# Two mixture-of-experts layers on one core: the second layer's first expert as a ninth slot of the first layer

## The chip, the cores and the metric

The kernel runs on one core of one Trainium2 chip. The metric is the device time of one execution in microseconds. PE is TensorE, DVE VectorE, ACT ScalarE, POOL GpSimd, SP SyncE (here only an issuer of DMAs and of waits).

## The reference, cut to what matters

```python
x = attention(q, k, v, i_gate, f_gate, o_gate)      # 3072 tokens x 320
# layer 1: pairs (token, expert) in falling order of logit; each expert takes 384 tokens
logits = x @ moe_w_gate
for idx in argsort(-logits.flatten()):
    tok, e = divmod(idx, 8)
    if assigned[tok] < 0 and counts[e] < 384: assigned[tok] = e; counts[e] += 1
x[assigned == e] = relu(x[assigned == e] @ moe_w1[e]) @ moe_w2[e]      # for each e
# layer 2: each token goes to the expert of its largest logit, without a limit
logits = x @ moe2_w_gate
expert_idx = argmax(logits, axis=1); gate_w = softmax(logits)[expert_idx]
out[mask] = gate_w[mask] * (relu(x[mask] @ moe2_w1[e]) @ moe2_w2[e])   # mask = expert_idx == e
```

w1 of an expert is 320x1024, w2 is 1024x320, all in float32.

## The kernel before, in words

**Products.** Each float32 matrix is split into a high and a low part (float32r). A *first product* (`up_products`, L593) multiplies one of eight pieces f of w1 with the rows of a slot in eight matmuls; ACT writes the high part of the hidden rows (`hidden_high`, L616), DVE the low part (`hidden_low`, L620). A *second product* (L1490 to L1492 in the first layer, `down_products`, L604, in the second) makes one tile of 128 result rows in eight steps of three matmuls; a slot of 384 rows has three tiles. Weights come in one expert ahead: w1 as 1024 KB and two times 256 KB (`load_w1`), w2 as 1280 KB (`load_w2`), each into one buffer that is free again when its low parts are done. High parts are made by ACT (L540, L547), low parts by POOL or DVE (L554 for w1, L560 for w2).

**Layer 1** (`routed_layer`, L635) has eight slots of 384 rows, one for each expert, in the order in which the experts fill up (POOL gathers the rows). Behind a slot's second products its result is kept in SBUF (`keep`), transposed on PE (`result`, L1386), and multiplied with the second layer's gate (`logits_tile`, L1405). DVE then routes it (`route`, L1146 to L1161), computes gates (L1163) and places (`places`, L1174): PE counts ranks (`ranks`, L1427), and POOL scatters each row with its token number and gate to the region of its expert in DRAM, `xs2` (`scatter`, L768). All this for slot e-1 is spread over slot e; DVE routes behind the last low part of slot e. For the last slot, 7, it stands behind its second products, tile by tile (`last_logits`, `last_ranks`), with `busy` matmuls on PE (L1374) that compute nothing.

**Layer 2** (`second_layer`, L1532) is a program block of its own. It begins when all scatters have landed. For each expert there is a first pass over 384 rows (`body(..., first=True)`) and then as many extra blocks of 128 rows as its count needs; the numbers come from `sh.bounds`, which DVE writes at the end of layer 1 (L1300 to L1313). A first pass loads the next expert's rows (SP, `load_rows`, two DMAs of 480 KB and 99 KB), transposes them on PE (L576), splits them on ACT (L582) and DVE (L587, L590); beside it the next weights are split. Every pass also loads the next 128 rows (160 KB and 33 KB) of the same expert and transposes them (`row_tile_r`, L1754), needed or not. Ends of regions are padded by SP (`pad_end`, L623, 322 KB each) and the last tiles by the loads of `xs2`. Results go out by POOL's scatters (L1617, L1622).

**What sets the order.** Every engine runs its own hand-written list in order; waits on semaphores tie the lists. So an instruction behind a wait starts no earlier than that wait ends, also on SP, whose DMAs leave in the order of its list. In `experts` (L1560) SP's list for expert 0 is: rows of expert 1, expert 0's extra rows, seven paddings, w1 of expert 2, then the extra block's next rows (L1576 to L1599); w2 of expert 2 is issued by ACT, after POOL's last low part of w2 of expert 1 (L1663).

Of the kernel before, what the change touches and what calls it, by code (L numbers as in the profile page):

```python
# [14 lines left out]
P = 128  # L15
# [13 lines left out]
NE = 8  # L29
# [605 lines left out]
def routed_layer(nc, a, sh):  # L635

    with ExitStack() as ctx:
# [47 lines left out]
        n_e = sb("n_e", [1, NE])  # L685
        p_last = [p_a, p_b, p_s]
# [15 lines left out]
        scattered = [sem(f"scattered{i}") for i in range(2)]  # L702
        block = ctx.enter_context(nc.Block())

# [30 lines left out]
        def _(sp):  # L735
# [17 lines left out]
            for x in scattered:  # L753
                sp.wait_ge(x, 16 * NT // 2)
            load_rows(sp, raw[:, 0, :, :], sh.xs2[0:CAP, :], sh.first_in)

        @block.gpsimd
        def _(pool):
# [24 lines left out]

            gather(0)
            low_w1(0, range(FT))
            for e in range(NE):
                low_w2(e, range(0, 6))
                if e + 1 < NE:
                    gather(e + 1)
# [3 lines left out]
                if e + 1 < NE:  # L793
                    low_w1(e + 1, range(FT))
            low_w2(NE, range(FT))
            for j in range(CT):
                scatter(NE - 1, [j], NE - 1 + j)
            for x in scattered:
                pool.wait_ge(x, 16 * NT // 2)

        @block.scalar
        def _(act):
# [48 lines left out]
            for j in range(CT):  # L851
                row_tile(0, j)
            for e in range(NE):
                kn = opens(e)
                for f in range(FT):
# [8 lines left out]
                    high_w2(e, (f,))  # L864
                if e + 1 < NE:
                    high_w1(e + 1, range(0, 3))
                    if e:
                        exps(e - 1, slice(0, CT))
                    keep(e, 0)
# [5 lines left out]
                    row_tile(e + 1, 2)  # L875
                    keep(e, 2)
            high_w1(NE, range(FT))
            exps(NE - 2, slice(0, CT))
            keep(NE - 1, 0)
            result(NE - 1, 0)  # L880
            high_w2(NE, range(FT))
            keep(NE - 1, 1)
            exps(NE - 1, slice(0, 1))
            result(NE - 1, 1)
            keep(NE - 1, 2)
            result(NE - 1, 2)
            exps(NE, slice(1, 2))
            exps(NE + 1, slice(2, 3))

        @block.vector  # L890
        def _(dve):
# [282 lines left out]
            def places(e, step, tiles, ranks):  # L1174

                n = tiles.stop - tiles.start
                dve.wait_ge(rank_psum, step + 1)
                V.tensor_tensor(pos[:, tiles, :], ranks.rearrange("p (j e) -> p j e", e=NE),
                                region[:, :].unsqueeze(1).to_broadcast([P, n, NE]), ALU.add)
# [52 lines left out]

            for e in range(NE):
# [14 lines left out]
                low_hidden(e, 3)  # L1248
                if kc:
# [8 lines left out]
                low_hidden(e, 5)  # L1258
                if kc:
                    list_rows(kc)  # L1260
# [9 lines left out]
                if e:  # L1270
# [3 lines left out]
                if e:  # L1274
# [4 lines left out]
                if e + 1 < NE:  # L1279
                    row_tile(e + 1, 0)  # L1280
                if kn:
                    compare_few(kn)
                if e == NE - 1:
                    low_w1(NE, range(FT))
                if e + 1 < NE:
                    row_tile(e + 1, 1)
# [3 lines left out]
                if e + 1 < NE:  # L1290
                    row_tile(e + 1, 2)
                if kn:
                    search(kn)
            for j in range(CT):
                step, tiles, bank_ = NE - 1 + j, slice(j, j + 1), p_last[j]
                route(step, tiles, bank_[:, 0:NE])
                gates(NE - 1, step, tiles)
                places(NE - 1, step, tiles, bank_[:, 32:32 + NE])

            dve.wait_ge(total_psum, 1)  # L1300
# [632 lines left out]
```

## Time and profile before

| | |
|---|---|
| median of 3 runs | 757.42 us (756.3 to 757.8) |
| the profiled execution's own time | 758.32 us |
| its span, first to last instruction | 756.6 us |
| PE busy | 691.5 us (91%) |
| DVE, ACT, POOL busy | 494.3 (65%), 293.1 (39%), 405.4 (54%) us |
| chain that ended last, PE's share on lines | L597 to L609, 1 to 5% of the span each |
| extra blocks of 128 rows in layer 2 | 5 (scatters from `y_r`) |

The profile shows one execution. A PE row gives start and duration of matmuls; the starts of two neighbours give the pace, as matmuls overlap. A bracket at the end of a row is the idle time before it on that engine, and what ended it. Attention lasts to about 193 us, layer 1 to about 500 us, layer 2 to the end.

### The profile page before, as it was taken

Reading aid. Unit: us, or ns where it says so; the run is one execution under the profiler, and the core shown is the slowest. Engines: PE = TensorE matmul, PEld = TensorE weight load, DVE = VectorE, ACT = ScalarE, POOL = GpSimd, SP = SyncE. Lnnn points to the kernel's source line nnn. Section 1 sums busy time; section 2 is a strip of 40 time slices with the busy share of each in tenths; the row PEclk is TensorE's granted clock in tenths of the full one; section 3 lists DMA queues with packets and bytes.
Section 4 is the critical chain, followed back from the end, with each engine's and each line's share of the span. In section 5 each row is a group of like instructions: output and inputs, shape, how many; then the busy total and the mean of one; then the engine's idle time right before and its main releaser. Section 6 shows DMA issues by size and latency. Waiting matters only on the chain. (4 is left out here: it accounts for less than half of the span.)

```text
span 756.6 us, 16703 instructions
## 1 busy us (share of the span) xinstructions
PE 691.5 (91%) x5161; PEld 647.0 (86%) x5161; DVE 494.3 (65%) x1485; ACT 293.1 (39%) x764; POOL 405.4 (54%) x550
## 2 busy tenths in 40 slices
PE   0899999999547999999999999789999999999996
PEld 0799999999426898998999999549999999999996
DVE  5799999999566676867775543736463655546651
ACT  4322223222004554555535546206252544526430
POOL 8787878887107836575766766513241135142351
PEclk9999999999656999999999999789999999999998
DMA  8977667762564333444344543726534066071510
GB/s 275 236 187 198 187 182 186 194 180 66 161 184 143 114 95 118 131 151 134 95 128 120 168 135 110 232 67 231 173 96 146 14 213 215 20 224 50 179 38 21
DMA packets 99643, 109.60 MB, mean 145 GB/s; under 512 B 39053, under 2 KB 83726, under 8 KB 99568
## 3 DMA queue, kind: packets, MB, share of 16 engines
q1 hardware_dynamic: 88384, 84.27, 38.8%
q0 software_dynamic: 4080, 12.61, 5.1%
q10 hardware_dynamic: 7104, 11.80, 4.7%
q8 instruction: 37, 0.61, 0.4%
q14 instruction: 38, 0.31, 0.1%
HBM read 89.45 MB, written 20.02 MB: 145 GB/s over the span
## 5 line engine op out<-in xcount | busy, mean ns | idle before, releaser
L560 POOL TENSOR_TENSOR parts_w2l<-all_w,parts_w2h 128x320 fp32r<-128x320 f32 x128 | 111.5, 894 | 136.9 <-ACT parts_w2h L547 136.5
L620 DVE SCALAR_TENSOR_TENSOR l_hl<-bank,l_hh 128x384 fp32r<-128x384 f32 (+1 forms) x168 | 82.8, 494 | 108.5 <-ACT l_hh L616 107.8
L616 ACT ACTIVATE l_hh<-bank 128x384 fp32r<-128x384 f32 (+1 forms) x168 | 73.7, 439 | 166.3 <-PE bank L601 166.3
L597 PE MATMUL bank<-l_xh,parts_w1h 128*128 128x384 f32 x256 | 91.6, 358 | 3.4 <-DVE l_xh L590 1.6
L598 PE MATMUL bank<-l_xl,parts_w1h 128*128 128x384 f32 x256 | 87.1, 340 | 0.0
L599 PE MATMUL bank<-l_xh,parts_w1l 128*128 128x384 f32 x256 | 86.8, 339 | 0.0
L607 PE MATMUL bank<-parts_w2h,l_hh 128*128 128x320 f32 x232 | 74.6, 321 | 0.0
L608 PE MATMUL bank<-parts_w2l,l_hh 128*128 128x320 f32 x232 | 71.7, 309 | 0.0
L609 PE MATMUL bank<-parts_w2h,l_hl 128*128 128x320 f32 x232 | 71.6, 309 | 0.0
L1490 PE MATMUL bank<-parts_w2h,l_hh 128*128 128x320 f32 x192 | 65.8, 343 | 0.0
L554 POOL TENSOR_TENSOR parts_w1l<-all_w,parts_w1h 128x384 fp32r<-128x384 f32 x64 | 62.1, 1005 | 0.2
L540 ACT ACTIVATE parts_w1h<-all_w 128x384 fp32r<-128x384 f32 x128 | 60.3, 515 | 3.2 <-DMA all_w<-in_moe_w 3.2
L1492 PE MATMUL bank<-parts_w2h,l_hl 128*128 128x320 f32 x192 | 59.7, 311 | 0.0
L1491 PE MATMUL bank<-parts_w2l,l_hh 128*128 128x320 f32 x192 | 59.7, 311 | 0.0
L547 ACT ACTIVATE parts_w2h<-all_w 128x320 fp32r<-128x320 f32 x128 | 54.9, 463 | 0.7 <-DMA all_w<-in_moe_w 0.7
L460 PE MATMUL bank<-att_qD,att_kT 128*128 128x256 f32 x192 | 53.9, 404 | 0.0
L474 PEld LDWEIGHTS bank<-att_v,att_Pm 128*128 128x128 f32 x384 | 50.9, 193 | 2.6
L597 PEld LDWEIGHTS bank<-l_xh,parts_w1h 128*128 128x128 f32 x256 | 48.6, 190 | 4.8 <-issue 3.1
L288 ACT ACTIVATE att_eGl<-bank 128x4 f32<-128x4 f32 x48 | 8.3, 173 | 109.1 <-DVE att_W L361 109.1
L229 POOL TENSOR_TENSOR att_W<-att_mask,att_colT 128x512 f32<-128x512 f32 x48 | 49.8, 1039 | 0.1
L773 POOL DMA_INDIRECT rows<-l_y,l_place_i x24 | 24.0, 998 | 47.7 <-DVE l_place_i L1189 43.5
L598 PEld LDWEIGHTS bank<-l_xl,parts_w1h 128*128 128x128 f32 x256 | 48.7, 190 | 0.0
(255 smaller groups left out, 1811.3 us busy)
## 6 DMA issues: line engine op xcount, KB each, us to landing
all_w<-in_moe_w SPq DMA_DIRECT2D x16, 1024.0 KB, 5.4
all_w<-in_moe_w SPq DMA_DIRECT2D x10, 1280.0 KB, 6.4
all_w<-in_moe_w SPq DMA_DIRECT2D x32, 256.0 KB, 6.5
all_w<-in_moe_w ACTq DMA_DIRECT2D x6, 1280.0 KB, 7.7
att_kT<-in_kT SPq DMA_DIRECT2D x24, 256.0 KB, 2.8
att_qD<-in_qT SPq DMA_DIRECT2D x48, 128.0 KB, 3.1
att_qT<-in_qT SPq DMA_DIRECT2D x24, 256.0 KB, 3.1
rows<-tok_pad SPq DMA_DIRECT2D x8, 483.0 KB, 7.3
```

Source lines behind the costliest of these rows:

```text
L540: nc.scalar.activation(sh.w1h[:, r, :, f], sh.w1[:, :, f], ACT.Copy).then_inc(sh.w1_high, 1)
L554: ops.tensor_tensor(sh.w1l[:, r, :, f], sh.w1[:, :, f], sh.w1h[:, r, :, f].bitcast(FP), ALU.subtract).then_inc(sh.w1_low, 1)
L560: ops.tensor_tensor(sh.w2l[:, r, p, :], sh.w2[:, p, :], sh.w2h[:, r, p, :].bitcast(FP), ALU.subtract).then_inc(sh.w2_low, 1)
L597: T.matmul(dst, sh.w1h[:, r, k, f], xh[:, k, :], start=k == 0, stop=False)
L598: T.matmul(dst, sh.w1h[:, r, k, f], xl[:, k, :], start=False, stop=False)
L599: T.matmul(dst, sh.w1l[:, r, k, f], xh[:, k, :], start=False, stop=False)
L607: T.matmul(dst, hh[:, f, cols], sh.w2h[:, r, f, :], start=f == 0, stop=False)
L608: T.matmul(dst, hh[:, f, cols], sh.w2l[:, r, f, :], start=False, stop=False)
L609: mm = T.matmul(dst, hl[:, f, cols], sh.w2h[:, r, f, :], start=False, stop=f == FT - 1)
L616: return nc.scalar.activation(hh, src, ACT.Relu)
L620: return nc.vector.scalar_tensor_tensor(hl, src, 0.0, hh.bitcast(FP), ALU.max, ALU.subtract)
L1490: T.matmul(dst, hh[:, f, j * P:(j + 1) * P], sh.w2h[:, r, f, :], start=f == 0, stop=False)
```

## The change

The two layers become one program block (`layers`). Slot 8 is the second layer's first pass over expert 0; its rows come from slots 0 to 6 alone. Where slot 7 has rows for expert 0, they are placed from row 384 of its region on, into the extra blocks (`region_last`: the start is moved up by what the first seven slots leave free). In slots 7 and 8 a result's logits come behind the first products 1, 2 and 3, its ranks behind product 5, and DVE routes behind low part 3 and computes gates and places behind low part 5. Row tiles for the next slot are transposed in the third tile of second products there, behind steps 1, 3 and 5 (before: slot 7 had none; elsewhere in the second and third tile; in the second layer's first passes in the first and second). `bounds` are written in slot 8, and every engine waits for them (`bounds_ready`) before its loop over the extra blocks of expert 0 (`blocks_left`). The `busy` matmuls go. The diff, cut to its core:

```diff
 PE, slots 7 and 8
-                    if f in (4, 6, 7) and e:
+                    if f in (4, 6, 7) and 0 < e < NE - 1:
                         logits_tile(e - 1, max(f - 5, 0))
+                    if f in (1, 2, 3) and e == NE - 1:
+                        logits_tile(e - 1, f - 1)
+                    if f == 5 and e == NE - 1:
+                        ranks(e - 1)
+                if e == NE - 1:
+                    totals(e - 1)
...
+                        if e == NE - 1 and j == 2 and f in (1, 3, 5):
+                            row_tile(e + 1, f // 2)
...
+            for f in range(FT):
+                if f == 0:
+                    pe.wait_ge(xT_done, CT * NE + CT)
+                pe.wait_ge(sh.w1_low, FT * NE + f + 1)
...
+                up_products(T, sh, up_bank(NE, f)[:, 0:CAP], 0, f, xh, xl).then_inc(up2_psum, 1)
+                if f < CT:
+                    result(NE - 1, f)
+                if 1 <= f <= CT:
+                    logits_tile(NE - 1, f - 1)
+                if f == 5:
+                    ranks(NE - 1)
+            totals(NE - 1)
+            for j in range(CT):
...
+                    if j == 2 and f in (1, 3, 5):
+                        row_tile2(1, f // 2, 0)
+                    if (j, f) == (2, 7):
+                        row_tile_r(0, 0, True)
+            pe.sem_inc(r_down, 1)
...
+            blocks_left(pe, body)
 SP
+                if s:
+                    sp.wait_ge(bounds_ready, 1)
+                    pad_end(sp, sh, 0, padded_0)
+                sp.wait_ge(scattered[0], 16 * CT * (NE // 2))
+                sp.wait_ge(scattered[1], 16 * CT * (NE // 2 - 1 + s))
...
+                load_rows(sp, raw2, rows2(s), sh.first_in)
+            sp.wait_ge(padded_0, 16)
+            load_rows(sp, raw_r, sh.xs2[CAP:CAP + P, :], r_in)
+            sp.wait_ge(sh.first_in, 2 * RLOAD)
+            for i in range(1, NE):
+                pad_end(sp, sh, i, padded2)
+            sp.wait_ge(sh.w1_low, FT * (NE + 2))
+            load_w1(sp, sh, a["moe2_w1"][2])
 POOL
+            low_w2(NE - 1, range(FT))
+            scatter(NE - 2, range(CT), NE - 2)
             low_w2(NE, range(FT))
-            for j in range(CT):
-                scatter(NE - 1, [j], NE - 1 + j)
...
+            scatter(NE - 1, range(CT), NE - 1)
...
+            first_block(0)
+            blocks_left(pool, body)
 ACT, behind slot 8's first products
+            def next_rows(g, e, first):
+                if first and e + 1 < NE:
+                    for j, pieces in enumerate((range(0, 3), range(3, 6), range(6, FT))):
+                        row_tile2(e + 1, j)
+                        high_w2(NE + e + 1, pieces)
+                act.wait_ge(rT_psum, g + 2)
+                rows_high(nc, xh_r, p_T[1], tile(0)).then_inc(rh_done, 1)
+                if first and e + 2 < NE:
+                    act.wait_ge(sh.w2_low, FT * (NE + e + 2))
+                    load_w2(act, sh, a["moe2_w2"][e + 2])
 DVE, slot 7 (slot 8 alike, without last_starts)
                 low_hidden(e, 3)
+                if e == NE - 1:
+                    route(e - 1, slice(0, CT), p_s[:, 0:CT * NE])
...
                 low_hidden(e, 5)
+                if e == NE - 1:
+                    gates(e - 1, e - 1, slice(0, CT))
+                    places(e - 1, e - 1, slice(0, CT), p_s[:, 32:32 + CT * NE])
...
+                if e == NE - 1:
+                    last_starts()
+                    low_w1(NE, range(FT))
+            block_bounds()
+            low_w1(NE + 1, range(FT))
+            store(0, 0)
+            row_tile2(1, 0)
+            row_tile2(1, 1)
+            store(0, 1)
+            row_tile2(1, 2)
+            tags(1)
+            row_tile_r(0)
+            store(0, 2)
```

In slot 7 ACT makes the high parts of w2 early: four at the end of slot 6, two each behind the first two hidden parts.

## Rows read from the trace of the kernel before

**Rows 1.** Busy time by stretch: stretch, length, PE, PEld, DVE, ACT, POOL, PEclk, DMA share, GB/s
```profile
480.00:490.00 10.00, 4.88 (x22) 3.75 (x21) 7.58 (x21) 1.07 (x4) 5.82 (x7) 0.66 0.90 281
```

**Rows 2.** Timeline of PE at the seam: start, duration, engine, line, operation, tiles, shapes, count
```profile
468.26 0.41 PE L1490 MATMUL bank<-parts_w2h,l_hh 128*128 128x320 f32 x1
...
485.72 0.19 PE L1424 MATMUL bank<-tok_seen,all_ones_b 128*128 128x8 bf16 x1 [5.12 <-DVE l_choice L1161]
...
509.77 0.41 PE L597 MATMUL bank<-l_xh,parts_w1h 128*128 128x384 f32 x1 [0.39 <-DVE l_xh L590]
```

**Rows 3.** Timeline of PE in slot 7's first products
```profile
453.67 0.34 PE L597 MATMUL bank<-l_xh,parts_w1h 128*128 128x384 f32 x1
...
455.07 0.49 PE L1386 MATMUL bank<-all_ident,l_y 128*128 128x128 f32 x3
455.32 0.42 PE L597 MATMUL bank<-l_xh,parts_w1h 128*128 128x384 f32 x1
...
461.63 0.82 PE L1405 MATMUL bank<-all_wg,l_yT 128*128 128x8 f32 x6
462.38 0.44 PE L597 MATMUL bank<-l_xh,parts_w1h 128*128 128x384 f32 x1
```

**Rows 4.** Timeline of DVE: gates and places of slot 6
```profile
472.00 0.18 DVE L1167 TENSOR_REDUCE l_total<-l_ex 128x3 f32<-128x24 f32 x1 [1.58 <-ACT l_ex L844]
...
473.94 0.16 DVE L1189 TENSOR_TENSOR l_place_i<-l_place,tok_one_t 128x3 uint32<-128x3 f32 x1
```

**Rows 5.** Timelines of DVE and POOL where both are at work
```profile
458.45 2.52 POOL L560 TENSOR_TENSOR parts_w2l<-all_w,parts_w2h 128x320 fp32r<-128x320 f32 x3
...
478.24 6.62 DVE L1154 TENSOR_TENSOR l_lg<-l_eq,l_top 128x8 f32<-128x8 f32 x1
478.24 6.59 POOL L560 TENSOR_TENSOR parts_w2l<-all_w,parts_w2h 128x320 fp32r<-128x320 f32 x8
...
523.49 4.52 POOL L560 TENSOR_TENSOR parts_w2l<-all_w,parts_w2h 128x320 fp32r<-128x320 f32 x5 [24.30 <-ACT parts_w2h L547]
524.03 0.74 DVE L554 TENSOR_TENSOR parts_w1l<-all_w,parts_w1h 128x384 fp32r<-128x384 f32 x1
```

**Rows 6.** Timelines of POOL, SP and PE: last scatter, row load, its transposes
```profile
498.22 0.97 POOL L773 DMA_INDIRECT rows<-l_y,l_place_i  x1 [3.94 <-DVE l_place_i L1189]
...
500.94 0.37 SPq L566 DMA_DIRECT2D parts_raw<-rows  x1
...
505.68 0.84 PE L576 MATMUL bank<-all_ident,parts_raw 128*128 128x128 f32 x6 [1.00 <-PEq L637]
```

**Rows 7.** Timelines of ACT and DVE: a row tile, and eight high parts
```profile
451.66 0.49 ACT L582 ACTIVATE l_xh<-bank 128x384 fp32r<-128x384 f32 x1 [1.21 <-PE bank L576]
...
452.62 0.29 DVE L590 TENSOR_TENSOR l_xh<-bank,l_xh 64x128 fp32r<-64x128 f32 x1
...
475.74 2.99 ACT L547 ACTIVATE parts_w2h<-all_w 128x320 fp32r<-128x320 f32 x8 [0.69 <-DMA all_w<-in_moe_w]
```

**Rows 8.** Timeline of PE: expert 0's extra block, and the row tile there
```profile
533.04 0.22 PE L597 MATMUL bank<-l_xh_r,parts_w1h 128*128 128x128 f32 x1
...
540.13 0.51 PE L576 MATMUL bank<-all_ident,parts_raw 128*128 128x128 f32 x3
```

**Rows 9.** Timelines of SP and ACT: DMAs issued during expert 0
```profile
514.38 8.40 SPq L627 DMA_DIRECT2D rows<-tok_pad  x7
524.80 0.39 SPq L520 DMA_DIRECT2D all_w<-in_moe_w  x1
...
531.78 0.39 ACTq L526 DMA_DIRECT2D all_w<-in_moe_w  x1
```

**Rows 10.** PE by stretches of 1 us: stretch, length, PE busy, PEclk, DMA share, GB/s
```profile
480.00:481.00 1.00, 0.60 (x5) 1.00 1.00 389
...
483.00:484.00 1.00, 0.00 (x0) 0.56 1.04 221
...
496.00:497.00 1.00, 1.00 (x6) 0.61 0.00 0
```

More of the change, by code:

```diff
@@ L782, in low_w2 @@
                     split_low_w2(nc, pool, nc.gpsimd, sh, s, s % 2, p)
+            begin(pool, r_stored)
+            sent = pool.alloc_register("l2_sent")
+            pool.reg_mov(sent, 0)
             gather(0)
             low_w1(0, range(FT))
[L786 removed]
+            for e in range(NE - 1):
                 low_w2(e, range(0, 6))
[L788 to L789 removed]
+                gather(e + 1)
                 low_w2(e, range(6, FT))
@@ L863, in _ @@
                         sides(e + 1)
[L864 to L867, printed above, removed]
-                        exps(e - 1, slice(0, CT))
-                    keep(e, 0)
+                    if e < NE - 1:
+                        high_w2(e, (f,))
+                    elif f < 2:
+                        high_w2(e, (4 + 2 * f, 5 + 2 * f))
+                    elif f == 4:
+                        exps(e - 1, slice(0, CT))
+                high_w1(e + 1, range(0, 3))
+                if e and e < NE - 1:
+                    exps(e - 1, slice(0, CT))
+                keep(e, 0)
+                if e < NE - 1:
                     high_w1(e + 1, range(3, 6))
@@ L875, in _ @@
                     row_tile(e + 1, 2)
+                    if e == NE - 2:
+                        high_w2(e + 1, range(0, 4))
                     keep(e, 2)
[L877 to L887, printed above, removed]
@@ new lines, in _ @@
+            for f in range(FT):
+                act.wait_ge(up2_psum, f + 2)
+                hidden_high(nc, hh[:, f, :], up_bank(NE, f)[:, 0:CAP]).then_inc(hh2_done, 1)
+                if f < CT:
+                    result(NE - 1, f)
+                if f < 2:
+                    high_w2(NE, (4 + 2 * f, 5 + 2 * f))
+                else:
+                    high_w1(NE + 1, (f - 2,))
+                if f == 4:
+                    exps(NE - 1, slice(0, CT))
+            high_w1(NE + 1, range(FT - 2, FT))
@@ L1289, in _ @@
                     bounds(kn)
-                if e + 1 < NE:
-                    row_tile(e + 1, 2)
+                row_tile(e + 1, 2)
                 if kn:
                     search(kn)
[L1294 to L1300, printed above, removed]
@@ L1310, in _ @@
-            d()
-            V.tensor_tensor_scan(n_e[:, :], one8[:, :], n_f[:, :], 0.0, ALU.mult, ALU.add)
-            d()
-            V.tensor_copy(sh.bounds[:, 1:NE + 1], n_e[:, :])
+            tags(0)
+            for f in range(FT):
+                dve.wait_ge(hh2_done, f + 2)
+                hidden_low(nc, hl[:, f, :], hh[:, f, :], up_bank(NE, f)[:, 0:CAP]).then_inc(h2_done, 1)
+                if f == 3:
+                    route(NE - 1, slice(0, CT), p_s[:, 0:CT * NE])
+                if f == 5:
+                    gates(NE - 1, NE - 1, slice(0, CT))
+                    places(NE - 1, NE - 1, slice(0, CT), p_s[:, 32:32 + CT * NE])
@@ L1370, in list_rows @@
                 mm.then_inc(slot_psum, 1)
-            def busy(n):
-                for _ in range(n):
-                    T.matmul(p_W[2][:, :], sh.ones_b[:, :], sh.ones_b[:, :].unsqueeze(1).to_broadcast([P, 4, P]), start=True, stop=True)
             def result(e, j):
```

510 lines of the change are left out of this document (239 added, 271 removed).

## The prediction

> **What bounds the kernel now.** I read the page first: PE is busy for 91% of the span and the chain that ended last runs over PE lines, so time is won only where PE stands still or does work for nothing. The table by slices shows one such place in the second half, near 480 us, and the table by stretches confirms it: between 480 and 490 us PE is busy for 4.88 us only, at a mean granted clock of 0.66 [rows 1]. Then I read PE's timeline there [rows 2]. The reader is to see four times: the first layer's slot 7 begins its second products at 468.26, PE ends the work that it has ready at 480.60 and waits 5.12 us for `choice`, to 485.72, and the second layer's first product comes at 509.77. So 29.2 us lie at the seam. What fills them is a chain in series: transposed result, logits, choice, ranks, place for slot 7's last tile, scatter to DRAM, the bounds, one more row load, its transposes; in between PE runs `busy` matmuls, which compute nothing. What would go on PE instead (expert 0's first pass, 509.77 to 533.04, then its extra block) depends on slot 7 hardly at all.
>
> **The change, in PE's order.** I follow PE from 453.67, the start of slot 7, with every duration from a row.
>
> *Slot 7, first products.* Eight products of 1.40 us each; after the first three a result's transposes of 0.25; three logits of 0.75, moved from behind products 4, 6 and 7 to behind 1, 2 and 3 [rows 3]. The third logits end at 462.5. Now DVE routes slot 6 behind low part 3, and there it meets POOL. The row: one L1154 of 128x8 took 6.62 us, as long as POOL's eight L560 beside it (6.59); against that, DVE's L554 took only 0.74 beside five L560 [rows 5]. In slot 7 POOL has nothing to wait for: its eight low parts start at 458.45 as before and, with the high parts made earlier, run 8 x 0.82 = 6.6 us, to about 465.1. I take the nearer row (same line, same partner): L1154 is held to about 465.2. From its end to the release of the ranks is 0.86 (484.86 to 485.72 [rows 2, 5]), so choice comes at 466.1; PE, through with product 5 at 465.35, loses 0.8. Two low parts, gates and places follow (2.1 us from L1167 to L1189's end [rows 4]): places at 469.4, and the totals cost PE 0.2 more. Second products begin at 469.65, against 468.26 [rows 2]: **1.4 later**.
> The Trainium skill (SBUF — State Buffer, section "SBUF: two separate sides") says that the pair of ports which VectorE and GpSimd share is an exclusive lock for one whole instruction. By that, L1154 waits for one L560 at most, the ranks hold PE no longer and the sum comes 0.8 lower; the row of 6.62 disagrees, the row of 0.74 agrees.
>
> *Slot 7, second products.* 24 x 0.44 = 10.6 us (seven steps lie between 468.26 and the ranks in the trace; from 480.60 back the same). Behind step 1 of the third tile (477.6) PE needs the rows of expert 0. Scatter of slot 6: POOL issues from 469.8, three DMAs 1.3 apart (0.97 for one, and its start), the third at 472.5; from such an issue to the load is 2.72, from the load to the transposes 4.74 [rows 6]. Rows at 479.95: **PE waits 2.4**. Three row tiles (0.25 each) and the rest end at 483.6; the last tile needs ACT and DVE (1.25 from ACT's start [rows 7], and the transposes before), so **PE waits 0.65**. Expert 0 begins at 484.25, not 509.77: 25.5 won. The start barrier, the block change and 54 `busy` matmuls are gone, without a cost of their own.
>
> *Slot 8, first products.* The 1.40 each, plus slot 7's three results (0.75), three logits (2.25), ranks, totals. POOL's last low parts end near 490.5, before L1154 comes at 494, so nothing is held; the places come by the same steps at 499.2, 0.2 after product 7. Second products from 499.5. So 15.2 us where the eight products alone make 11.2: **4.0 of the gain given back**.
>
> *Slot 8, second products.* Behind step 1 of the third tile (507.45) PE needs expert 1's rows, and these need slot 7's scatter: third issue 502.1, load 504.9, rows 509.6 [rows 6]. One 322 KB padding write is queued ahead of them on SP, so 0 to 1 us more. **PE waits 2.2**. Before, these rows were loaded under first products, at no cost. End with the expert-0 extra row tile: 513.7.
>
> *The extra block of expert 0.* It is there before, too (533.04 [rows 8]), and by the reference on these inputs 494 rows choose expert 0, four of them from slot 7, so the shifted start adds no block. It needs its row tile from ACT, which now takes three tiles (0.5 each), eight high parts (2.99 for eight) and this tile in a row from 509.9 [rows 7], to 515.2; DVE's tags meet POOL's low parts (to 515.6), and its two products follow: start 516.5, **PE waits 2.8**. Then ACT issues a weight load only after POOL's last low part (519.6), and stands in front of the block's hidden parts: PE loses about 1.5 at product 4. Eight products take 7.1 (533.04 to 540.13), so PE stands ready for the next row tile at 525.1.
> That tile's rows are queued on SP behind seven paddings (8.40 us [rows 9], now from 509.7) and expert 2's first weights. Before, these weights left at 524.80 and ACT's second ones at 531.78; now both leave at 518.2 and 519.8, and the rows at 520. That is 3.0 MB; at the 389 GB/s that one slice reached [rows 10] 7.9 us from about 519, so at 527 at the latest and earlier where the first weights go ahead; at the 281 of [rows 1] 10.7 us, so near 530. I take 526.3 (the faster slice is weights too): **PE waits 1.2**. Bounds: 0 and 5.
>
> *Sum.* The row tile of the extra block moves from 540.13 to 526.3: **13.8 us won**. Behind it the code is the old one. The profiled span goes from 756.6 to 742.8; this execution took 758.32, 0.9 above the median 757.42, so the median goes to **743.6**. A change under 0.2% (1.5 us) could not be told from none.
>
> **Rivals.**
> *Clock falls once* (0.18). The granted clock fell at 483.6, 3 us after PE had stopped at 480.60, and came back at 496.6 [rows 2, 10]: 13 us at 1.2 GHz, in which 6.5 us of work are lost if PE is busy all through. My waits of 2.4, 2.2 and 2.8 are shorter, but not by much. One fall costs 6.5 less the 1.2 of the last wait: 748.9.
> *Slower: the clock falls at all three waits* (0.04). 19.5 less 1.2 makes 761.9. The point from which it decides: waits as long as the idle stretch ahead of that fall, so row loads 0.6 to 0.8 us slower than [rows 6].
> The Trainium skill (TensorE: Matmul & The Clock Gate, "HAM oscillation — how this bites in real kernels") describes just that, a data wait in each pass that starts the next one cold. The fall in [rows 10] agrees, for one long wait; whether waits of 2 to 3 us do it too, no row of this seam shows.
> *DVE gets the port between POOL's parts* (0.10): the 0.74 row against the 6.62 row [rows 5]. Ranks do not hold PE, everything behind comes 0.8 earlier: 742.8.
> *Rows come earlier* (0.12). If slot 7's and slot 8's rows land without a wait (for it: [rows 6] is one sample of each of the two latencies; against it: it is a sample with little other traffic), 2.4 and 2.2 are won more: 739.0.
> *The seam is only moved* (0.03): some wait I don't see, in ACT's or SP's new order, eats the gain; within 1.5 of 757.4.
> My forecast, 743.6, has 0.53; its own range, by the bounds of that landing (0 to 5) and the padding ahead of them, is 741.5 to 748.5. The range of 8 in 10 takes in one fall and most of the early rows: **738.5 to 750.5**. Faster 0.93, same 0.03, slower 0.04.
>
> **What would show it.** Right: PE's transposes of expert 0's rows wait about 2.4 us for a DMA inside slot 7's third tile; first product of expert 0 near 484; 15 us of first products in slot 8; a second wait of about 2 us there; the extra block's row tile near 526, waiting for a DMA; L1154's successor in slot 7 long, in slot 8 short; clock at 1.00 from 470 to 530. Wrong: a stretch at 0.50 there, a wait over 4 us at either row load, extra blocks more than five, or a first pass of expert 0 that starts after 490.

## The result, and the profile after

The changed kernel takes **751.67 us** (median of 4 runs, 750.64 to 752.21); the kernel before took 757.18 us beside it (4 runs, 756.3 to 757.8). The ratio is 0.9924 (95% interval 0.99 to 0.9947): faster, by 5.5 us, where 13.8 us and 743.6 us were forecast, and outside the range of 738.5 to 750.5. The profiled execution took 752.21 us, 0.5 above its median, with a span of 750.5 us (756.6 before): 6.1 us of span. Some executions, of the kernel before too, lose 6 to 10 us more ahead of 265 us, so the experiments below are also compared by stretches that begin behind that point.

The page of the changed kernel, busy time by engine, looks like that of before. PE lost 8.9 us of busy time, and its share is the same: the `busy` matmuls that went had taken 15.3 us, and the rest of PE's work takes 6.4 us longer than before:

```profile
PE 682.6 (91%) x5111; PEld 646.5 (86%) x5111; DVE 487.9 (65%) x1460; ACT 292.2 (39%) x762; POOL 404.7 (54%) x550
```

The table by stretches tells more (stretch, length, busy time of PE, PEld, DVE, ACT, POOL, granted clock, DMA share, GB/s). The first line answers to [rows 1]:

```profile
480.00:490.00 10.00, 9.54 (x64) 9.08 (x63) 3.44 (x10) 6.01 (x17) 3.38 (x4) 1.00 0.29 79
505.00:515.00 10.00, 5.73 (x41) 5.25 (x39) 5.42 (x13) 4.50 (x12) 5.48 (x7) 0.98 0.71 240
514.00:515.00 1.00, 0.28 (x2) 0.31 (x2) 0.95 (x3) 0.00 (x0) 1.00 (x2) 0.78 0.90 328
515.00:516.00 1.00, 1.00 (x6) 1.00 (x6) 1.00 (x1) 0.00 (x0) 1.00 (x2) 0.50 0.90 315
520.00:530.00 10.00, 8.78 (x42) 8.62 (x42) 1.75 (x6) 1.66 (x6) 0.00 (x0) 0.50 1.02 317
535.00:536.00 1.00, 1.00 (x8) 1.00 (x8) 0.00 (x0) 0.00 (x0) 0.00 (x0) 0.98 0.00 0
```

The old hole is gone: from 480 to 490 PE is busy for 9.54 us at full clock (4.88 at 0.66 before). A new one stands 25 us later. In the ten microseconds to 515 PE is busy for 5.73 us, and in the slice from 514 the granted clock falls from 1.00 to 0.50 of 2.4 GHz. It is back at 535.0. In these 20 us PE shows one gap, of 1.22 us, and works at half speed. A busy share near 100% hides that; the column of the granted clock shows it.

PE's timeline of the changed kernel, in the order of the prediction's steps; it answers to [rows 2, 3, 8]:

```profile
465.62 0.18 PE L1656 MATMUL bank<-tok_seen,all_ones_b 128*128 128x8 bf16 x1 [0.31 <-DVE l_choice L1303]
...
478.25 0.55 PE L576 MATMUL bank<-all_ident,parts_raw 128*128 128x128 f32 x3 [1.31 <-DMA parts_raw<-rows]
...
482.58 0.44 PE L597 MATMUL bank<-l_xh,parts_w1h 128*128 128x384 f32 x1 [0.46 <-DVE l_xh L590]
...
498.11 0.39 PE L1791 MATMUL bank<-parts_w2h,l_hh 128*128 128x320 f32 x1
...
507.85 0.55 PE L576 MATMUL bank<-all_ident,parts_raw 128*128 128x128 f32 x3 [1.57 <-DMA parts_raw<-rows]
...
511.54 0.49 PE L576 MATMUL bank<-all_ident,parts_raw 128*128 128x128 f32 x3
514.73 0.45 PE L597 MATMUL bank<-l_xh_r,parts_w1h 128*128 128x128 f32 x1 [2.70 <-DVE l_xh_r L590]
...
529.83 0.88 PE L576 MATMUL bank<-all_ident,parts_raw 128*128 128x128 f32 x3 [1.22 <-DMA parts_raw<-rows]
...
536.08 0.34 PE L597 MATMUL bank<-l_xh,parts_w1h 128*128 128x384 f32 x1
```

The reader is to follow what is left of the gain. Expert 0 starts at 482.58 instead of 509.77, 27.2 us earlier. Its extra block starts at 514.73 instead of 533.04: 18.3. The next row tile is at 529.83 instead of 540.13: 10.3. Expert 1 starts at 536.08 instead of 544.02: 7.9. That it shrinks to some 17 us by the extra block was forecast. Of the 10.4 that go between the block's start and expert 1, 2.7 were forecast (16.5 to 13.8); the other 7.7 were not.

The last row answers to nothing shown before. It is the drain on POOL that ends a program block, of the kernel before (L637 between its two blocks, L1534 at its end) and of the changed one (L637 at its end): minimum, median and maximum in ns, and the start.

```profile
L637 POOLq DRAIN  x1: 3988/3988/3988, 501.1 to 501.1; - x1
```
```profile
L1534 POOLq DRAIN  x1: 2441/2441/2441, 753.9 to 753.9; - x1
```
```profile
L637 POOLq DRAIN  x1: 6368/6368/6368, 743.9 to 743.9; - x1
```

The work ended 10.0 us earlier (the drain starts at 743.9, before at 753.9), but the drain at the end is 3.93 us longer. It is the last thing that happens, with nothing beside it.

### The profile page after: what moved, and what is told of

It reads as the page before. It is cut to its first block, busy times and chain, and to the rows that moved or that the text cites. A ratio compares the mean times of both kernels' runs of the same rounds, so it can differ in the third digit from the quotient of the medians.

```text
span 750.5 us, 16499 instructions
## 1 busy us (share of the span) xinstructions
PE 682.6 (91%) x5111; PEld 646.5 (86%) x5111; DVE 487.9 (65%) x1460; ACT 292.2 (39%) x762; POOL 404.7 (54%) x550
## 4 chain that ended last, share of the span: by engine, by line
PE 53%; DVE 6%; issue 3%; DMA 3%; DVEq 3%; ACT 2%; SPq 1%; POOL 1%; POOLq 0%
PE bank L597 6%; PE bank L598 6%; PE bank L599 6%; PE bank L607 4%; PE bank L609 4%; PE bank L608 4%; PE bank L1720 3%; PE bank L601 3%; PE bank L600 3%; PE bank L1722 3%; PE bank L1721 3%; PE bank L576 3%; DMA parts_raw<-rows 2%; PE bank L1568 2%; DVEq L1293 1%
## 5 line engine op out<-in xcount | busy, mean ns | idle before, releaser
L560 POOL TENSOR_TENSOR parts_w2l<-all_w,parts_w2h 128x320 fp32r<-128x320 f32 x128 | 111.0, 890 | 124.2 <-ACT parts_w2h L547 123.9
L598 PE MATMUL bank<-l_xl,parts_w1h 128*128 128x384 f32 x256 | 86.9, 339 | 0.0
L599 PE MATMUL bank<-l_xh,parts_w1l 128*128 128x384 f32 x256 | 86.8, 339 | 0.0
L607 PE MATMUL bank<-parts_w2h,l_hh 128*128 128x320 f32 x208 | 67.9, 326 | 0.0
L608 PE MATMUL bank<-parts_w2l,l_hh 128*128 128x320 f32 x208 | 65.2, 313 | 0.0
L609 PE MATMUL bank<-parts_w2h,l_hl 128*128 128x320 f32 x208 | 65.2, 313 | 0.0
L1720 PE MATMUL bank<-parts_w2h,l_hh 128*128 128x320 f32 x192 | 65.1, 339 | 0.0
L1722 PE MATMUL bank<-parts_w2h,l_hl 128*128 128x320 f32 x192 | 59.4, 309 | 0.0
L1721 PE MATMUL bank<-parts_w2l,l_hh 128*128 128x320 f32 x192 | 59.3, 309 | 0.0
L598 PEld LDWEIGHTS bank<-l_xl,parts_w1h 128*128 128x128 f32 x256 | 48.9, 191 | 0.0
L599 PEld LDWEIGHTS bank<-l_xh,parts_w1l 128*128 128x128 f32 x256 | 48.7, 190 | 0.0
```

The source lines that it names most:

```text
L560: ops.tensor_tensor(sh.w2l[:, r, p, :], sh.w2[:, p, :], sh.w2h[:, r, p, :].bitcast(FP), ALU.subtract).then_inc(sh.w2_low, 1)
L598: T.matmul(dst, sh.w1h[:, r, k, f], xl[:, k, :], start=False, stop=False)
L599: T.matmul(dst, sh.w1l[:, r, k, f], xh[:, k, :], start=False, stop=False)
L607: T.matmul(dst, hh[:, f, cols], sh.w2h[:, r, f, :], start=f == 0, stop=False)
L608: T.matmul(dst, hh[:, f, cols], sh.w2l[:, r, f, :], start=False, stop=False)
L609: mm = T.matmul(dst, hl[:, f, cols], sh.w2h[:, r, f, :], start=False, stop=f == FT - 1)
```

## The experiments

Beside the medians I give two stretches of the profiled execution: S, from PE's first product of slot 8 to its first product of expert 1, and E, from the same product of slot 8 to the end of the span. "POOL's order" in the table is the edit of x6_port below, which also moves expert 2's second weights from ACT to SP.

| kernel | median, us | S, us | E, us |
|---|---|---|---|
| forecast for the change | 743.6 | 45.9 | 258.6 |
| the changed kernel | 751.67 | 53.50 | 267.9 |
| one drain more (x1_drain) | 747.16 | 51.35 | 261.8 |
| ten matmuls (x2_busy) | 752.45 | 52.24 | 266.6 |
| rows first (x3_rows) | 750.05 | 51.10 | 265.5 |
| POOL's order (x11_alone) | 750.63 | 51.21 | 265.7 |
| matmuls, rows (x4_both) | 750.51 | 49.41 | 263.8 |
| matmuls, POOL's order (x12_norows) | 749.80 | 51.97 | 266.6 |
| rows, POOL's order (x13_nobusy) | 750.12 | 51.03 | 265.4 |
| matmuls, rows, POOL's order (x6_port) | 746.65 | 43.13 | 257.5 |
| these and two drains (x7_best) | 736.14 | 43.16 | 251.5 |
| no matmuls, ACT's and DVE's order (x8_order) | 741.68 | 42.10 | 250.4 |

(Forecast: S is 526.3 + 3.9 - 484.25, where 3.9 is the old way from the row tile to expert 1, 540.13 to 544.02; E is 742.8 - 484.25.) The kernel with one more drain has the changed kernel's code on PE throughout S, and its S is 2.1 us shorter: the half clock begins at the same place (514.5) but lasts 17.1 us there and 20.4 in the changed kernel. So a difference of 2 us between two S is within what one kernel shows, and must not be read as an edit's worth. Behind S the executions agree: from expert 1 to the start of the end drain all the kernels of the table take 207.8 to 208.0 us.

**x1_drain: is it the drain that ate the end?**

```diff
 POOL
             scatter(NE - 1, range(CT), NE - 1)
+            pool.drain()
```

> Edit: one more drain on POOL behind the scatter of slot 8's results, where POOL then waits some 7 us for the first pass of expert 0 to give its results; nothing else is changed. Theory A (the time of the drain that ends the block grows with the indirect DMAs that POOL has issued since its last drain, 77 in 6.37 us, so 0.083 us each): the new drain takes about 4 us and is hidden, the last one falls from 6.37 to about 2.4 us, and the median goes from 751.7 to about 747.8. Rival B (the tail is a fixed wait for the last writes, or goes by all indirect DMAs of the program): the last drain stays near 6.4 us and the median at 751.7 or above. Either way nothing before 501 us moves, and the extra block of expert 0 starts at 514.7.

Measured: median 747.16 us, ratio 0.9864 (0.9809 to 0.992). The two drains of this kernel:

```profile
L871 POOLq DRAIN  x1: 7756/7756/7756, 497.8 to 497.8; - x1
```
```profile
L637 POOLq DRAIN  x1: 2447/2447/2447, 741.5 to 741.5; - x1
```

The end drain is 2.45 us, as long as that of the kernel before, to 0.01. The new one is entered while POOL is still to issue three scatters, the last of which ends at 501.5; it ends at 505.5, 3.99 us behind that, and delays nothing, as POOL's next work comes at 509.2. Theory A holds: 747.8 was expected. 3.92 of E's 6.1 us are the drain; the other 2.15 are the difference in S, in which the trace shows no part of the drain.

**x2_busy, x3_rows, x4_both: the half clock and the late rows.** Two suspects for the loss between 511.5 and 536: the clock, and the rows of the extra block's next tile, which land at 529.6 (issued at 519.79, 9.8 us to landing in the rows of the DMA issues), behind the weights:

```profile
516.18 0.39 SPq L520 DMA_DIRECT2D all_w<-in_moe_w  x1
516.62 1.38 SPq L522 DMA_DIRECT2D all_w<-in_moe_w  x2
519.22 0.38 SPq L566 DMA_DIRECT2D parts_raw<-rows  x1
519.79 0.56 SPq L567 DMA_DIRECT2D parts_raw<-rows  x1
```

```diff
 x2_busy, PE behind slot 8's second products
+            pe.wait_ge(bounds_ready, 1)
+            for _ in range(10):
+                T.matmul(bank[7][:, :], sh.ones_b[:, :], sh.ones_b[:, :].unsqueeze(1).to_broadcast([P, 4, P]), start=True, stop=True)
 x3_rows, SP
-            sp.wait_ge(sh.w1_low, FT * (NE + 2))
-            load_w1(sp, sh, a["moe2_w1"][2])
...
                 if first and e == 1:
+                    sp.wait_ge(sh.w1_low, FT * (NE + 2))
+                    load_w1(sp, sh, a["moe2_w1"][2])
 x4_both: both
```

> Edit: ten matmuls of 128x512 that compute nothing go on TensorE into the 2.7 us in which it waits for the row tile of expert 0's extra block (511.5 to 514.7). Theory A (two bounds, the half clock and the late rows, cover each other): granted clock 1.00 through 522, the block's first products end near 522 and not 528.6, but the next row tile's rows still land near 529.6, so TensorE stands about 7 us there, the clock falls there, and expert 1 starts between 533.5 and 536: median 0 to 2.4 us under 751.7. Rival B (the clock alone is what was lost): expert 1 starts near 528, and the median goes to about 744. Rival C (the clock does not hang on that wait): a stretch at 0.50 from 515 in spite of the matmuls, and 752.

> Edit: on SP, the first weights of expert 2 are loaded behind the rows of the extra block's next tile, not ahead of them. Theory A (two bounds cover each other): those rows land near 520, the next row tile no longer waits for a DMA, but the half clock from 514.8 stays, so the row tile is at about 528.6 (not 529.83), and expert 1 starts at about 534.9: median about 1.2 us under 751.7. Rival B (the rows alone were the loss): expert 1 starts near 528 and the median goes to about 744.

> Edit: both of the other two, the ten matmuls in TensorE's 2.7 us wait and the rows ahead of expert 2's first weights on SP. Theory A (either bound alone hides the other): granted clock 1.00 from 510 on, rows in time, next row tile at 522 to 523, expert 1 starts near 526 to 527, and the median goes down by 9 to 10 us, to about 742, the end drain unchanged. Rival B (the two are independent, or something else is late next, as the hidden parts or the second weights of expert 2): the gain is no more than the sum of the two edits alone.

Measured: 752.45, 750.05 and 750.51 us. The first two edits are worth little alone, as theory A had it. In x3_rows the way was the forecast one (half clock from 515.1, no wait for rows, expert 1 at 533.99), though the rows landed at 525.5 and not near 520. In x2_busy it was not: the clock did stay at 1.00 into the block, but it fell at 528.2, 5.4 us behind the block's first product and ahead of the late rows, for which PE waited 1.94 us and not 7. x4_both did not come out: 742 was expected, and theory A fell; its rival, that something else is late next, was right. What it was stands in PE's and DVE's timelines of the kernel with both edits, and in its stretches:

```profile
522.32 0.30 PE L597 MATMUL bank<-l_xh_r,parts_w1h 128*128 128x128 f32 x1 [0.53 <-DVE l_xh_r L590]
...
525.60 0.30 PE L597 MATMUL bank<-l_xh_r,parts_w1h 128*128 128x128 f32 x1 [1.30 <-DVE l_y L1418]
```
```profile
521.96 2.91 DVE L1425 COPY l_tag_next<-parts_raw 128x2 f32<-128x2 f32 x1
524.90 0.55 DVE L1418 TENSOR_SCALAR l_y<-bank,l_tag 128x320 f32<-128x320 f32 x1
```
```profile
522.00:527.00 5.00, 3.37 (x29) 3.29 (x29) 3.91 (x5) 0.72 (x3) 4.52 (x6) 1.00 0.75 221
527.00:528.00 1.00, 1.00 (x11) 1.00 (x10) 0.40 (x3) 0.28 (x1) 0.30 (x1) 0.91 0.92 220
528.00:538.00 10.00, 10.00 (x46) 10.00 (x46) 2.32 (x9) 1.60 (x5) 0.00 (x0) 0.50 1.03 332
```

The matmuls did their work: the wait ahead of the block fell from 2.70 to 0.53. But the block's third product then waits 1.30 us for a result that DVE writes out (L1418), since DVE is caught in L1425, a copy of 128x2 that takes 2.91 us; POOL's last three L560 run from 522.31 for 2.52. The clock falls at 527.8, 2.2 us behind the end of that wait. In x2_busy the same wait of 1.30 stands ahead of the fall. In the changed kernel the same L1425 takes 2.91 (514.36) and the wait cannot be seen, because at half clock PE is late anyway. Removing the first bound uncovered a third.

**x6_port: all three.**

```diff
 POOL, first_block, expert 0: the pieces 5 to 7 behind the three scatters
-                    if e + 1 < NE:
+                    if e + 1 < NE and (e or not j):
...
+                if e == 0:
+                    low_w2(NE + 1, range(5, FT))
 ACT: load_w2 for expert 2 not here
-                if first and e + 2 < NE:
+                if first and 0 < e and e + 2 < NE:
 SP, body, behind load_rows(sp, raw_r, ...)
+                if first and e == 1:
+                    sp.wait_ge(sh.w2_low, FT * (NE + 2))
+                    load_w2(sp, sh, a["moe2_w2"][2])
```

> Edit: the kernel with the ten matmuls and the rows ahead of the weights, and besides POOL makes expert 1's last three low weight parts (8 L560 in all, pieces 5 to 7) behind its three output scatters and not between them, and SP and not ACT issues expert 2's second weights. Theory A (in the run with ten matmuls and early rows the clock fell because of the 1.30 us wait inside the extra block, which comes from DVE's L1425 held 2.91 us beside those three L560): L1425 takes about 0.2 us, no product of the extra block waits over 0.5 us, granted clock 1.00 from the second products of slot 8 to expert 1, expert 1 starts about 11 us behind the extra block's first product (7.1 of products and 3.9 of second products at full clock) instead of 17.3 there and 21.4 in the changed kernel, median 742 to 745. Rival B (the fall hangs on the waits ahead of the block, 1.5 and 0.5 us, and not on the one inside it): a stretch at 0.50 from about 5 us into the block as in that run, median near 749.

Measured: 746.65 us (742.16 to 751.12), above the 742 to 745 expected; in the profiled execution slot 8 starts 9.2 us late. S is 43.13, 10.4 us below the changed kernel and 8.2 below its repeat with a drain. Behind slot 8 theory A holds in each point: L1425's successor, L1430, takes 0.33 us, no product inside the block waits, the clock stays at 1.00, and from the block's first product (523.83) to expert 1 (534.89) it is 11.1 us, where 7.1 and 3.9 were expected.

```profile
523.47 0.33 DVE L1430 COPY l_tag_next<-parts_raw 128x2 f32<-128x2 f32 x1
```

The edit moves POOL's work and a DMA issue of ACT together; no run tells the two apart.

**x12_norows, x13_nobusy, x11_alone: leave one out, and the third alone.** With the two earlier single edits, x4_both and x6_port these make the table complete: each edit alone, each pair, all three.

> Edit: of the three edits (ten matmuls; rows ahead of expert 2's first weights; POOL's three low parts behind its scatters and the second weights from SP) the rows are left out. Theory A (all three lie in series, each alone gives little): the block's products run at 1.00 and end 7.1 us after their start, and the rows, behind 1.3 MB of first weights but no longer beside the second ones, land 0 to 3 us late; where the wait is over 2 us the clock falls behind it, at expert 1's second products of slot 8's successor; from slot 8's first product to the end 258 to 262 us (267.9 in the changed kernel, 257.5 with all three). Rival B (the rows are no bound once the second weights are out of their way): 257.5.

> Edit: of the same three edits the ten matmuls are left out. Theory A (the 2.7 us wait ahead of the block, behind the 1.5 us for rows, is by itself enough for the clock to fall): granted clock 0.50 from about 514.8, the block's eight products take 13 to 14 us and not 7.1, and from slot 8's first product to the end 264 to 266 us, as with the rows alone (265.5). Rival B (the fall needs the 1.3 us wait inside the block as well): clock 1.00, 257.5 to 259.

> Edit: of the three edits (ten matmuls; rows ahead of expert 2's first weights; POOL's three low parts behind its scatters and the second weights from SP) the third alone. Theory A (three bounds in series, the first of them the 2.7 us wait ahead of the block): the clock still falls near 514.8, L1425 is short, the block's eight products still take 13 to 14 us, the rows are in before they end, and from slot 8's first product to the end 264 to 268 us, near the changed kernel (267.9) and its repeat with a drain (261.8, or 265.7 with the drain's 3.9 put back). Rival B (the third edit carries the gain of 10 us by itself): 257.5 to 260.

Measured: 749.80, 750.12 and 750.63 us; E 266.6, 265.4 and 265.7. The last two are as theory A had them: with the wait of 2.70 (2.69) in place the clock falls within 0.4 us of its end, whatever else is mended. The first is theory A with a wrong size, outside its 258 to 262: the block ran at full clock and PE was ready for the row tile at about 529.8, but the rows came not 0 to 3 but 5.87 us late, and in that wait the clock fell after all (at 531.4):

```profile
522.45 0.30 PE L597 MATMUL bank<-l_xh_r,parts_w1h 128*128 128x128 f32 x1 [0.54 <-DVE l_xh_r L590]
535.66 0.88 PE L576 MATMUL bank<-all_ident,parts_raw 128*128 128x128 f32 x3 [5.87 <-DMA parts_raw<-rows]
```

So the three bounds stand one behind the other. S is 53.50 and, with the drain alone, 51.35 without any of the three edits, 51.1 to 52.2 with any single one, 49.4 to 52.0 with any two, 43.1 with all three. Every one of the six kernels that mend one or two shows a stretch at 0.50.

**x7_best and x8_order: what the change can give.** x7_best is x6_port with the drain of x1_drain and a second one on POOL, behind the output scatters of the last expert but one. x8_order has no matmuls that compute nothing; it shortens the 2.7 us wait itself:

```diff
 x8_order: ACT, next_rows, expert 0
                         row_tile2(e + 1, j)
-                        high_w2(NE + e + 1, pieces)
+                        if e:
+                            high_w2(NE + e + 1, pieces)
...
                 rows_high(nc, xh_r, p_T[1], tile(0)).then_inc(rh_done, 1)
+                if first and e == 0:
+                    high_w2(NE + 1, range(FT))
 x7_best and x8_order: POOL, body, and the drain of x1_drain
                     first_block(e)
+                    if e == NE - 2:
+                        pool.drain()
```

In x8_order DVE also makes the block's tile ahead of `store(0, 2)` and `tags(1)`, and POOL all eight low parts of expert 1 behind its scatters; rows first and the second weights from SP as in x6_port.

> Edit: the kernel with POOL's late low parts, and two drains on POOL where it idles: behind the scatter of slot 8's results and behind the output scatters of the last expert but one. Theory A (0.083 us of the last drain per indirect DMA since the drain before): the last drain falls from 6.37 to 0.5 us or less, 5.9 us, the two drains are hidden, and the median is 5 to 6 us below that of the kernel without them, 737 to 739. Rival B (a drain in the second layer delays output scatters that TensorE waits for): no more than the 3.9 us of the first drain alone.

> Edit: no matmuls that compute nothing; instead the wait of 2.7 us is shortened: ACT makes the four row tiles in a row and the eight high weight parts of expert 1 behind them, DVE makes the extra block's tile before it reads the tags, POOL makes all eight low parts behind its three output scatters; rows ahead of the weights, second weights of expert 2 from SP and both drains as in the other kernel. Theory A (the wait is ACT's and DVE's order, not the arithmetic): TensorE waits about 1.2 us ahead of the extra block and not 2.7, the clock stays at 1.00, expert 1 starts 12 to 13 us behind the end of slot 8's second products, and the median is 736 to 739. Rival B (waits of 1.5 us for rows and 1.2 us ahead of the block are still enough for the clock to fall): a stretch at 0.50 in the extra block, median 742 to 746.

Measured: x7_best 736.14 us (735.4 to 744.28), ratio 0.9727 (0.9667 to 0.9786): 20.5 us under the 756.66 of the kernel before beside it, nearly four times what the change alone gave. Its end drain takes 293 ns, and E is 6.0 below that of x6_port, where the drain lost 6.1. The drain came out as theory A had it, and the median lies 0.9 under its 737. PE's timeline and stretches of x7_best:

```profile
514.71 0.30 PE L597 MATMUL bank<-l_xh_r,parts_w1h 128*128 128x128 f32 x1 [0.57 <-DVE l_xh_r L590]
...
521.88 0.51 PE L576 MATMUL bank<-all_ident,parts_raw 128*128 128x128 f32 x3
...
525.76 0.34 PE L597 MATMUL bank<-l_xh,parts_w1h 128*128 128x384 f32 x1
```
```profile
520.00:530.00 10.00, 10.00 (x71) 10.00 (x71) 3.66 (x12) 2.72 (x7) 1.00 (x1) 1.00 0.97 261
```

The extra block starts within 0.02 us of where it starts in the changed kernel, and expert 1 10.3 us earlier, without the useful work ahead of it having changed.

x8_order: 741.68 us (734.16 to 742.76), above the 736 to 739 expected. In the profiled execution the clock is at 0.50 twice between 250 and 265 us, in slot 0, and slot 8 comes 6.5 us late. Behind that it is the shortest of all (S 42.10, E 250.4). Its wait ahead of the block is 1.69 us, not the 1.2 expected, and the clock stayed at 1.00 there, so theory A holds for the block, and not for the median. Which of the two kernels is faster the medians don't tell.

**x9_old: the drain in the kernel before.** The same second drain, in the old code, behind the output scatters in POOL's loop over the experts:

```diff
+                    if e == NE - 2:
+                        pool.drain()
```

> Edit: the kernel before the change, with one more drain on POOL behind the output scatters of the last expert but one. Theory A (the last drain goes by the indirect DMAs since the drain before it, 29 in 2.44 us): the last drain falls to 0.5 us or less and the median by about 2.0 us, to 755.5. Rival B (the tail is the landing of the last writes): the last drain stays at 2.4 us, median 757.5.

```profile
L1534 POOLq DRAIN  x1: 298/298/298, 751.3 to 751.3; - x1
```

The end drain falls from 2.44 to 0.30 us, as theory A had it. The median is 755.84 us, 0.8 below the 756.66 beside it, ratio 0.9994 (0.9956 to 1.0033): the comparison does not settle the 2 us, the drain's own row does.

**x10_addr: why the second layer's products became quicker.** The second layer's first products take 336 ns a record in the changed kernel and 339 in the kernel before.

```diff
         sb, sem = allocators(nc, ctx, "l1")
+        xh, xl = sb("xh", [P, 3, CAP], FR), sb("xl", [P, 2, CAP], FR)
...
-        xh, xl = sb("xh", [P, 3, CAP], FR), sb("xl", [P, 2, CAP], FR)
```

> Edit: in the changed kernel the tiles xh and xl, the moving operand of all first products, are allocated first in the block, where the second layer's own tiles lay in the kernel before; nothing else. Theory A (the second layer's first products run at 336 ns a record and not 339 because they now read the first layer's tile at its address): both layers' first products go to about 339 ns, the pace from one to the next from 0.1733 to 0.1767 us, and the median rises by some 2 to 3 us. Rival B (the pace hangs on what else runs, not on the address): 336 ns stay, median 751.7.

Measured: 752.47 us (4 runs, 750.15 to 753.16). The groups of PE's instructions from 560 to 700 us, in the second layer, of the changed kernel and of this one (busy us, mean ns):

```profile
L598 PE MATMUL bank<-l_xl,parts_w1h 128*128 128x384 f32 x72 | 24.2, 336 | 0.0
L599 PE MATMUL bank<-l_xh,parts_w1l 128*128 128x384 f32 x71 | 23.9, 336 | 0.0
```
```profile
L599 PE MATMUL bank<-l_xh,parts_w1l 128*128 128x384 f32 x70 | 23.8, 340 | 0.0
L598 PE MATMUL bank<-l_xl,parts_w1h 128*128 128x384 f32 x70 | 23.7, 339 | 0.0
```

340 and 339 ns are the values of the kernel before, so the place of the tiles decides over the last 1%; theory A is right about the records. (The tiles allocated in between move too, but of a first product's operands only these two do.) The pace from one product to the next goes with it (0.1767 us on average between neighbouring L598 and L599 of 128x384, 0.1733 in the changed kernel, 0.1768 in the one before). From expert 1 to the start of the end drain it is 209.1 us, for 207.8 in the changed kernel and 209.9 before. The median rose by 0.8 us only, within the spread, where 2 to 3 were expected.

## Why the prediction was wrong, step by step

The plan of the two slots was right and its waits a little too large. What was lost was lost behind them, in the extra block of expert 0, and at the very end.

*Slot 7.* L1154's successor, L1296, was to be held to the end of POOL's series. It was: 1.49 us from 463.21, to 464.70, with POOL's eight L560 ending at 464.66; in slot 8, with POOL through, the same line takes 0.18:

```profile
463.21 1.49 DVE L1296 TENSOR_TENSOR l_lg<-l_eq,l_top 128x24 f32<-128x24 f32 x1
...
492.68 0.18 DVE L1296 TENSOR_TENSOR l_lg<-l_eq,l_top 128x24 f32<-128x24 f32 x1
```

PE lost 0.31, not 0.8: slot 7, and POOL's series in it, began 0.45 earlier than before, while PE was through with product 5 only when forecast (465.3). The rule of the Trainium skill (SBUF — State Buffer, section "SBUF: two separate sides"), that the shared ports are a lock for one instruction, would have let L1296 go after one L560 of 0.83 us; here, and with L1425 (2.91 beside three L560), the DVE instruction was held to the end of the series, so for these lines the measurement decides for the row of 6.62 [rows 5].

*Row loads.* The two waits were 1.31 and 1.57, for 2.4 and 2.2. Second products began at 468.8 and 498.1 (469.65 and 499.5 forecast), expert 0 at 482.58 (484.25), the extra block at 514.73 (516.5). The wait ahead of the block was 2.70, forecast 2.8. All of this is the forecast, 0.9 to 1.8 us early. The waits were put too large in good part because the row of 4.74 [rows 6] was read as the load's time. Its bracket names L637, the change of blocks: the second load of it, issued at 501.35, landed 3.6 us later, at 504.9, and PE stood until 505.68. In the changed kernel it is 3.97 and 4.26 from the load to the transposes.

*The extra block: the step that failed.* "Eight products take 7.1" took them at full clock. They took 13.9 (514.73 to 528.62), as the granted clock fell at the end of the wait of 2.70. The prediction had this as a rival with 0.18, because its own waits were "shorter, but not by much" than the 3 us ahead of the fall in [rows 2, 10]. That row was misread: a mean of 0.56 in the slice from 483 puts the fall at 483.1, 2.5 us behind PE's stop at 480.60, so the wait of 2.8 was longer than that stretch, and the step had no ground to take full clock behind it. The other mistake was to price three waits one by one against one idle stretch. This one came 4 us behind another of 1.57, and PE was busy for 5.73 of the 10 us to 515; that the shorter one helped is argued, since no run has the wait of 2.70 without one of about 1.5 ahead of it. That the block lost its time to the half clock is shown by x6_port, x7_best and x8_order: where the wait ahead of the block is filled or shortened, and the other two bounds are gone, the clock stays at 1.00 and S is 8 to 11 us shorter. The rival also undercharged it: the half clock lasted 20 us (17 in x1_drain), not the 13 of [rows 10], and took 2.4 more from expert 0's second products (529.83 to 536.08 is 6.25, before 3.89). What the Trainium skill says of this (TensorE: Matmul & The Clock Gate, "HAM oscillation — how this bites in real kernels") agrees: a wait for data left the next stretch cold.

*The loss at product 4* was put at 1.5 and on ACT's weight load. At full clock it is 1.30, at the third product, and on DVE behind L1425 (x2_busy, x4_both). The order "DVE's tags meet POOL's low parts" was in the text, but only the first of the copies was priced.

*The late rows: a term mis-sized.* Taken: 526.3, from 389 GB/s; bound 5 us. Measured: 529.83. The transfers left earlier than forecast (516.18 and 517.27, for 518.2 and 519.8) and still landed later. From 516.2 to 529.6 the DMA engines moved 4.0 MB at 297 GB/s. So two things were wrong: the rate of 389, and the 3.0 MB, which left out what runs beside the weights, the last paddings, POOL's scatters and expert 2's rows (issued at 521.19). At 297 the 3.0 MB alone would have ended near 526.5. The text's other value, "near 530" by the 281, comes close only because its later start makes up for the missing bytes. In x12_norows, without the second weights beside them, the rows still came 5.87 us late at full clock. The wait of 1.22 that the trace shows equals the forecast 1.2 by chance, since PE itself was 3.5 us late.

*The end: a step not taken.* "Behind it the code is the old one" overlooked that joining two blocks into one removes a drain in the middle. It took 3.99 us there (L637 of the kernel before, from 501.1 to 505.1), and nearly all of it beside the row load, which landed at 504.9; now one drain at the end covers both halves. Its growth of 3.9 was put at nothing, without a reason, and it is what took the result out of the range: with the old drain the median would be about 747.7, which the range had taken in with the fall of the clock.

*Sum.* 13.8 forecast, less 3.5 (row tile at 529.83), less 2.4 (second products at half clock), plus 2.1 behind expert 1 (about 1.3 by the products' pace, as x10_addr shows, and an idle 0.6 us at 612.5 of the kernel before), less 3.9 (drain): 6.1 of span, as measured. In the median, 5.5.

What stays open is how much waiting the clock bears here. It fell after waits of 1.57 and 2.70, after 1.53, 0.53 and 1.30 (x4_both), and after 1.64, 0.55 and 1.30 (x2_busy); it stood after 1.52 and 1.69 (x8_order), and after 1.51 and 0.55 (x6_port). When it falls varies too: in x10_addr, with waits of 1.57 and 2.70 as well, the block's first products ran at 1.00 and the fall came at 517.2, 1.9 us behind the end of the second wait; in the changed kernel it came 0.1 ahead of that end. And how long it lasts varies, from 10 us (x4_both) to 20 (the changed kernel).

## What to carry to other kernels

After filling a long idle stretch, look for the short waits that the new order leaves close together, and read the granted clock there, not the busy share: here two short waits (2.7 and 1.3 us) and rows that came late cost 8 to 10 of the 27 us won. Where an edit at a suspected bound gives nothing, test the suspects together before acquitting any: of three bounds in series, mending one or two gave at most 4.1 of 10.4 us, and 2.1 of these lie within what the unmended code shows by itself. When two program blocks become one, count the indirect DMAs of both and put a drain where POOL idles.

## What the runs showed of the hardware

A drain on POOL takes about 0.083 us for each indirect DMA that POOL issued since the last drain, most of which landed long before: counted from the trace's indirect DMAs, 77 in 6.37 us (changed kernel), 48 in 3.99 and 29 in 2.44 (kernel before, block change and end), and 0.3 for the three that are left in x7_best and x9_old. Time alone does not explain it: the blocks that end in 3.99 and 2.44 us of drain are 306 and 249 us long. It can be paid early, where POOL has nothing to do; a drain there took a little more than this rate (26 DMAs in 2.6 us from the end of POOL's last scatter, in x9_old).

A small copy on DVE (128x2, 0.33 us where POOL's series is moved away) can be held for a whole series of POOL instructions (2.91 us), and from there make PE wait (1.30 us); the edit with POOL's new order removed all of it. Not every copy is held: L1412, of 128x6, took 0.16 us at 512.63 in the midst of POOL's five L560 of the changed kernel, and the L1413 behind it was held to their end (0.86 us).

The address of the moving tile changes a matmul of 128x384 by about 1% (336 to 339 ns).
